# Attention outputs formed with tokens on partitions, in a kernel of linear attention and two expert layers

## The diff under test

The operands of the output matmuls trade places: receivers and masked scores become the stationary side, state and values the moving side. The accumulator then has tokens on partitions and 96 channels as columns for each tile. The copy to `y_ch` and the six transposes are gone. VectorE adds `cur_v` to the accumulator directly, in two instructions of three tiles each, and the waits that named the copies and transposes now name the sums.

```diff
-                if i >= 0:
-                    for g in range(G):
-                        act.wait_ge(s_y, 2 * i + g + 1)
-                        if i >= 1:
-                            act.wait_ge(s_yback, i)
-                        act.activation(y_ch[:, g * TG * P:(g + 1) * TG * P], yps[g][:, 0:TG * P], ACT.Copy).then_inc(s_yev, 1)
...
-            def outputs(i):
+            def outputs(i, g):
                 b, q = i // (H // 2), i % (H // 2)
-                dve.wait_ge(s_yback, i + 1)
+                dve.wait_ge(s_y, 2 * i + g + 1)
                 dve.wait_ge(s_curv, i + 1)
-                dve.tensor_tensor(x_tok[:, b * NT:(b + 1) * NT, 2 * q * D:2 * (q + 1) * D].rearrange("p n (h d) -> p n h d", h=2),
-                                  turn_wk[:, 0:S].rearrange("p (n h c) -> p n h c", h=2, c=64)[:, :, :, 0:D],
-                                  cur_v[:, :, :, :], ALU.add).then_inc(s_yout, 1)
+                n0 = b * NT + g * TG
+                dve.tensor_tensor(x_tok[:, n0:n0 + TG, 2 * q * D:2 * (q + 1) * D],
+                                  yps[g][:, 0:TG * 2 * D].rearrange("p (n c) -> p n c", c=2 * D),
+                                  cur_v[:, g * TG:(g + 1) * TG, :, :].rearrange("p n h d -> p n (h d)"), ALU.add).then_inc(s_yout, 1)
...
-                if n == 0 and i == 1:
-                    pe.wait_ge(s_taken, 4)
-                if n == 0 and i >= 2:
-                    pe.wait_ge(s_yout, i - 1)
+                if n == 0 and i >= 1:
+                    pe.wait_ge(s_taken, 5 * (i - 1) + 4)
...
                 if i >= 1:
-                    pe.wait_ge(s_yev, 2 * i - 1 + g)
+                    pe.wait_ge(s_yout, 2 * i - 1 + g)
                 for n in range(g * TG, (g + 1) * TG):
-                    c = n % TG * P
-                    pe.matmul(yps[g][:, c:c + P], state_diag[q][:, n, :, :].rearrange("p h e -> p (h e)"),
-                              r_tile[q][:, n * P:(n + 1) * P], start=True, stop=False, skip_group_check=True)
+                    c = n % TG * 2 * D
+                    pe.matmul(yps[g][:, c:c + 2 * D], r_tile[q][:, n * P:(n + 1) * P], state_diag[q][:, n, :, 0:D],
+                              start=True, stop=False, skip_group_check=True)
                     for h in two:
-                        mm = pe.matmul(yps[g][64 * h:64 * h + D, c:c + P], v_sb[:, i, h, n, :], scores_sb[g][h][:, n % TG, :],
+                        mm = pe.matmul(yps[g][:, c + h * D:c + (h + 1) * D], scores_sb[g][h][:, n % TG, :], v_sb[:, i, h, n, :],
                                        start=False, stop=True, skip_group_check=True)
                 mm.then_inc(s_y, 1)
-
-            def turn_outputs(i):
-                if i + 1 < PAIRS:
-                    pe.wait_ge(s_taken, 5 * (i + 1) + 4)
-                pe.wait_ge(s_yev, 2 * i + 2)
-                for n in range(NT):
-                    mm = pe.transpose(turn_wk[:, n * P:(n + 1) * P], y_ch[:, n * P:(n + 1) * P], ident[:, :])
-                mm.then_inc(s_yback, 1)
```

More of the change, by code:

```diff
@@ L110, in attention @@
         state_diag = [sb(f"state_diag{i}", [P, NT, 2, 64]) for i in two]
-        y_ch = sb("y_ch", [P, S])
         turn_wk = ps("turn_wk", [P, 1024])
@@ L138, in attention @@
         s_y = sem("s_y")
-        s_yev = sem("s_yev")
-        s_yback = sem("s_yback")
         s_yout = sem("s_yout")
@@ L192, in _ @@
                     if i >= 1:
-                        pool.wait_ge(s_yout, i)
+                        pool.wait_ge(s_yout, 2 * i)
                     pool.tensor_tensor(cur_v[:, :, :, :], v_sb[:, i, :, :, :].rearrange("p h n d -> p n h d"),
@@ L371, in _ @@
                 if i >= 0:
-                    outputs(i)
+                    for g in range(G):
+                        outputs(i, g)
                 if i + 1 < PAIRS:
@@ L489, in _ @@
                     turn_back(i + 1)
-                if main:
-                    turn_outputs(i)
                 if ahead:
```

## The program it belongs to

```python
for t in range(S):
    kt, vt, rt, wt = (k[:, :, t], v[:, :, t], r[:, :, t], w[:, :, t])
    cur = np.einsum('bhd,bhe->bhde', u[None] * kt, vt)
    y[:, :, t] = np.einsum('bhd,bhde->bhe', rt, state + cur)
    state = wt[:, :, :, None] * state + np.einsum('bhd,bhe->bhde', kt, vt)
# x = y with tokens as rows and the 8*48 = 384 channels as columns
# dense layer:  out += P[:, e:e + 1] * (np.maximum(x @ w1[e], 0.0) @ w2[e])   for e in 8 experts
# routed layer: the same product, for each token only the expert of its largest logit
```

## Baseline

| what | before |
| --- | --- |
| median of the timed runs | 1298.12 us |
| span of the profiled execution | 1301.9 us |
| TensorE matmul busy, whole span | 1201.8 us, 92% |
| weight loads busy | 1043.4 us, 80% |
| VectorE / ScalarE / GpSimd busy | 43% / 30% / 27% |
| attention stage | from the start to about 195 us |
| last pair: first instruction of its last copy to `y_ch` | 192.49 us |
| last pair: its output matmuls, at granted clock 0.50 | 184.42 to 192.44 us |
| a score group (half a pair) at granted clock 1.00 / 0.50 | 2.64 us / about 4.2 us |
| three output tiles at granted clock 1.00 | 121.24 to 123.55 us, 0.77 us a tile |

### One profiled run, no edit

The page is one execution under the profiler, slowest core; times in us unless marked ns, Lnnn a source line. Parts: engine busy times, 40 slices in busy tenths (PEclk is TensorE's granted clock), DMA queues, the critical chain, the costliest instruction groups (busy, mean ns, idle before and its releaser), DMA issues. The chain is left out here.

```text
span 1301.9 us, 17853 instructions
## 1 busy us (share of the span) xinstructions
PE 1201.8 (92%) x6758; PEld 1043.4 (80%) x6758; DVE 561.8 (43%) x924; ACT 395.2 (30%) x690; POOL 355.7 (27%) x275
## 2 busy tenths in 40 slices
PE   4998989999999999999999999999999808899997
PEld 3676757999999998999999899999999507777776
DVE  4767635522222222122222222222222428999997
ACT  3333315221221221221221221221111317666664
POOL 2334325210210220220220220120000035676665
PEclk7788869999999999999999999999999959999999
DMA  8211004120020011002002002000000069889881
GB/s 242 73 38 38 2 1 162 53 97 1 1 91 7 1 56 43 1 11 86 1 1 97 2 1 97 1 1 1 1 1 1 0 208 339 280 305 320 303 288 58
DMA packets 66867, 107.69 MB, mean 83 GB/s; under 512 B 16601, under 2 KB 55294, under 8 KB 66800
## 3 DMA queue, kind: packets, MB, share of 16 engines
q1 hardware_dynamic: 64816, 101.96, 23.2%
q0 software_dynamic: 1984, 4.75, 0.9%
HBM read 98.17 MB, written 9.89 MB: 83 GB/s over the span
## 5 line engine op out<-in xcount | busy, mean ns | idle before, releaser
L769 DVE SCALAR_TENSOR_TENSOR h_lo<-hid,h_hi 128x512 fp32r<-128x512 f32 x192 | 132.7, 691 | 572.7 <-ACT h_hi L705 572.7
L705 ACT ACTIVATE h_hi<-hid 128x512 fp32r<-128x512 f32 x192 | 115.0, 599 | 631.2 <-PE hid L819 631.2
L681 POOL TENSOR_TENSOR w_lo<-raw,w_hi 128x384 fp32r<-128x384 f32 x112 | 114.9, 1027 | 554.5 <-ACT w_hi L697 554.5
L832 PE MATMUL acc<-w_hi,h_hi 128*128 128x384 f32 x768 | 260.4, 339 | 0.0
L832 PE MATMUL acc<-w_hi,h_lo 128*128 128x384 f32 x768 | 260.1, 339 | 0.0
L832 PE MATMUL acc<-w_lo,h_hi 128*128 128x384 f32 x768 | 259.4, 338 | 0.0
L819 PE MATMUL hid<-x_hi,w_lo 128*128 128x512 f32 x576 | 227.0, 394 | 0.0
L819 PE MATMUL hid<-x_lo,w_hi 128*128 128x512 f32 x576 | 226.9, 394 | 0.0
L819 PE MATMUL hid<-x_hi,w_hi 128*128 128x512 f32 x576 | 226.2, 393 | 0.4 <-issue 0.4
L832 PEld LDWEIGHTS acc<-w_lo,h_hi 128*128 128x128 f32 x768 | 144.1, 188 | 8.9
L832 PEld LDWEIGHTS acc<-w_hi,h_hi 128*128 128x128 f32 x768 | 144.1, 188 | 8.1
(11 more groups left out here) (233 smaller groups left out, 1397.9 us busy)
## 6 DMA issues: line engine op xcount, KB each, us to landing
raw<-in_moe_w SPq DMA_DIRECT2D x54, 1536.0 KB, 7.7
rows<-filler SPq DMA_DIRECT2D x19, 194.0 KB, 8.6
m_x<-rows SPq DMA_DIRECT2D x19, 194.0 KB, 3.5
raw_w<-in_w SPq DMA_DIRECT2D x8, 288.0 KB, 3.0
raw_r<-in_r SPq DMA_DIRECT2D x8, 288.0 KB, 3.3
raw_k<-in_k SPq DMA_DIRECT2D x8, 288.0 KB, 4.3
v_sb<-in_v SPq DMA_DIRECT2D x16, 144.0 KB, 4.3
out_y<-m_y,m_token POOLq DMA_INDIRECT x19, 6.5
```

Of the source, the lines that this page charges most:

```text
L681: pool.tensor_tensor(lo[q][m][:, a:b], raw[m][:, a:b], hi[q][m][:, a:b].bitcast(F32), ALU.subtract).then_inc(s_wlo, 1)
L705: act.activation(h_hi[st % HB][:, :], hid[st % HB][:, :], ACT.Relu).then_inc(s_hhi, 1)
L769: dve.scalar_tensor_tensor(h_lo[st % HB][:, :], hid[st % HB][:, :], 0.0, h_hi[st % HB][:, :].bitcast(F32), ALU.max, ALU.subtract).then_inc ...
L832: mm = pe.matmul(acc[j][:, 0:DM], a[st % HB][:, j * P:(j + 1) * P], b[q][1][:, f * DM:(f + 1) * DM], start=(f == 0 and x == 0), stop=(f == ...
```

## A guess before measuring

TensorE was taken as nearly the only limit in attention. Low-clock pairs, less savings, added some 15 us and the last pair's end took off about 2.5, giving 1311 us, range 1286 to 1332.

## On the chip

New time over old: 1.0075, so slower.

Over 20 runs each the changed kernel takes a median of 1308.43 us against 1298.07 us before. The ratio is 1.0075, with a 95% interval of 1.0052 to 1.0099. Its runs also spread more: 1298.86 to 1317.84 us, against 1295.08 to 1307.6 us before. The profiled execution of the changed kernel has a span of 1312.4 us, that of the kernel before 1301.9 us, so the two traces differ by 10.5 us and the medians by 10.4.

What follows compares the result with a forecast made beforehand.

Steps and rivals of the forecast that it cites:

- The transposes were not on the path: Before the increments: six output transposes, 1.46 us, removed; increments wait for key rows anyway, TensorE idles about 1.15 us, nothing gained.
- Half the moving columns, little gain: Output matmuls, 384 columns a tile for 768: six weight loads remain, so only 0 to 1.5 us saved a pair.
- The prediction's upper bound: Output matmuls: low-clock tiles near 0.8 us would save 1.5 us in each pair.
- The end of the last pair: Last pair's exposed copy, transposes and sum: one short add replaces them, about 2.5 us less.
- The clock: After the masked-scores wait: without output transposes the rise may not come; increments, current and scores run low, some 15 us more.
- a disturbed pair: Attention pair whose clock does not rise: 2.5 to 6 us more, part regained when other transposes raise the clock.
- The prediction's sum: Attention stage: some 15 us more over six or seven pairs, less savings; last pair about 2.5 us less; forecast 1311 us.
- The rival: Output matmuls: their new form, 128-wide weights loaded for 48 moving columns, is what costs; 1308 to 1316 us with six transposes back.

## Afterwards

### Why the prediction was right: the clock came back later, and little on the path got shorter to pay for it

The main cause of the measured outcome is the granted clock of TensorE. With the six output transposes gone, it stays at 1.2 GHz through work that used to run at 2.4 GHz: its mean from 28 to 190 us fell from 0.76 to 0.64, and the attention stage ends 10.6 us later, as much as the whole program lost (medians 1298.07 and 1308.43 us). In the traces the low stretch of a pair grew from about 7 us to about 17, because the clock now rises only near the end of the twelve transposes of the next pair's receivers and keys. Six transposes of a constant in the same place, whose result nobody reads, brought the clock back to 0.76 and the time to 1297.3 us; three float32 matmuls there brought it to 0.78 and 1295.3 us. The other runs say the same: the median granted clock of the whole execution is 0.947 before (in the runs beside the put-in work), 0.930 in the changed kernel, and 0.942 and 0.948 with the transposes and the matmuls put in; among the 20 runs of the changed kernel the shortest (1298.86 us) had 0.942 and the longest (1317.84 us) 0.919.

The time by itself bears the prediction out only a little: it held slower for 0.53 and faster for 0.38, and its range of 1286 to 1332 us covered both. What bears it out are its steps.

**The transposes were not on the path. Right but for 0.3 us.** The prediction said that the increments wait for the copied key rows anyway, so that the removal of 1.46 us of transposes leaves a hole of about 1.15 us and gains nothing. The hole measured 0.90 us, once in each of seven pairs, and the increments start 2.41 us behind the turned keys instead of 2.73: the transposes had held them up by 0.3 us. The wait of 0.30 us that the prediction read was that of the first weight load, while the transposes' last matmul was still running.

**Half the moving columns, little gain. Right, at the small end.** The output matmuls of a token tile were put at some 0.75 us at the high clock and 0.8 to 1.3 us at the low one. They took 0.67 and 1.28 us, against 0.77 and 1.32 before. Six weight loads of 128 columns set the pace instead of the streaming. The own term shows what such a load costs, since it has twelve of them with only two moving columns each. From its start to the start of the work behind it pass 1.36 us at the high clock (before, 133.01 to 134.37) and 2.58 at the low one (139.20 to 141.78), so 113 and 215 ns a load; six make 0.68 and 1.29 us, as measured. The prediction had taken 125 ns from the 1.50 us of the whole row, which holds the end of the last matmul too, hence its 0.75.

```profile
133.01 1.50 PE L441 MATMUL score<-head_rows,ruk 128*128 128x2 f32 x12
134.37 0.85 PE L390 MATMUL turn_wk<-ident,spread_w 128*128 128x128 f32 x6
...
139.20 2.72 PE L416 MATMUL score<-head_rows,ruk 128*128 128x2 f32 x12
141.78 1.52 PE L365 MATMUL turn_wk<-ident,spread_w 128*128 128x128 f32 x6
```

The Trainium skill, "TensorE: Matmul & The Clock Gate", section "LDWEIGHTS (loading the stationary operand)", says that the load's time goes by its columns and not by its rows; the trace agrees in direction, since the loads of the scores term became wider with the change (128 columns for 48, with 128 rows in both) and lasted longer: four of them show 0.97 us busy at the low clock, four of the old ones 0.24. The prediction's upper bound, a gain of 1.5 us a pair, was far off; the gain was 0.04 us a tile at the low clock and 0.10 at the high one, so at most 0.6 us for the six tiles of a pair.

**The end of the last pair. Right.** The prediction said that one short add in place of the copy, the transposes and the sum saves 2.5 us there. From the last output matmul to the end of the sum it went from 2.9 to 0.5 us, 2.4 us less.

**The clock. Right in direction and size, wrong on what raises it.** The prediction expected that without the output transposes the clock might not rise in front of the increments, the own term and the scores, and priced a disturbed pair at 2.5 to 6 us more. A step is measured here from the moment when VectorE masks the second score group of a pair to the same moment of the next pair. Before, the six steps in the trace took 23.4 us once and then 20.5 to 20.6; after, they took 23.5, 23.3, 22.7, 19.6, 26.5 and 23.3 us. Without the first that is 23.1 us on average, and 2.5 us more a pair, the low end of the price; the step with the low stretch of 34 us took 6 us more, and the one in which the clock stayed high through the hole (19.6 us) 0.9 less. Part of the slowness was hidden: TensorE had waited 1.98 us for the masked scores in front of the second output group, and this wait shrank to 1.0 us at most, because VectorE needs the same 6.8 us from the first masked group to the second in all but the last pair of both traces, however slow TensorE is. What ran slower for good was the rest of the path: increments 1.31 us for 0.79, own term 2.72 for 1.50, a score group 4.18 for 2.64. The prediction said that other transposes would bring the clock back; the trace shows it, near the end of the twelve that turn the next pair's receivers and keys, in five of the pairs. The six steps together took 12.7 us more, and what stands before and behind them, with the shorter end of the last pair, gave 2.1 back. The prediction's sum was 13 us more in all, and 10.4 were measured.

The prediction held twelve back-to-back transposes to be what raises the clock, since nothing else had in the steady pair that it read. That was too narrow: three ordinary float32 matmuls in that place did at least as well, 1295.3 us. And it was too sure: with six transposes put back the clock rose at them in two of seven pairs and stayed low behind them in two others. Nor is it simply that TensorE must not idle: with the own term moved into the hole, TensorE was busy without a break and the clock stayed at 0.50 in a stretch of 8 us; that kernel took 1307.3 us. And the hole alone does not hold the clock down: with the old form of the output matmuls and no transposes, the work behind the hole ran fast in four of seven pairs. The Trainium skill, same page, section "Part 1: The HAM clock gate (the "warmup" mystery)", says that the throttled clock is the default and activity releases it. The traces agree in that each rise out of the low state in the attention stage stands behind work of TensorE, but a full busy row in the profile is not enough for it: in the kernel before, TensorE shows 24.00 of 24 us busy from 24 to 48 us, at 0.50.

```profile
24.00:48.00 24.00, 24.00 (x167) 0.50 0.44 108
```

**The rival, that the new form of the matmuls costs, falls.** With the new form and three matmuls put in, the kernel was faster than before (ratio 0.9963, 0.9939 to 0.9988), and with six transposes put in no slower (0.9983, 0.9949 to 1.0018). With the old form and the copies and transposes out, it took 1309.05 us against 1308.43 with the new form; its ratio to the kernel before, 1.0046 (0.9997 to 1.0095), is less certain.

**What stays open.** The rise is not certain in any version. With the three matmuls put in, the clock stayed at 0.50 behind them in two of the seven pairs (84 to 92 us is one) and was at 1.00 throughout in two others. So it is shown that such work in this place raises the mean clock, not how it does. A pair that ran wholly low took 26.8 us (old form, no transposes), one that ran high 17.6 us (three matmuls put in), from one masked group to the next, so a few such pairs more or fewer could make the spread of 19 us among the runs of the changed kernel. What decides it within a run was not isolated.

### What to carry to other kernels

Before taking work off TensorE, look at what released the instruction behind it: if that was another engine, the removal makes a hole and hardly a gain. Then look at the granted clock around the place; if the clock rises there, the price may be the following work at the lower clock, here 10 us in all, and matmuls that nobody reads can be worth their time, as they were here. Swapping the operands to stream fewer columns pays little where the weight loads then set the pace: here 0.77 us a tile became 0.67.

### What the runs showed of the hardware that was not expected

- A row of full busy share does not tell the clock: with the own term moved early TensorE was busy for 8.00 of 8 us at 0.50, and for 25.88 of 26.78 us at 0.50 with the old matmuls and no transposes.
- Added work made the kernel faster than the one without it: three float32 matmuls a pair, 21 in all, took the median from 1308.4 to 1295.3 us.
- Loads of 128-column weights took 113 ns each at 2.4 GHz and 215 ns at 1.2 GHz where they set the pace; they follow TensorE's clock.
- One TensorE gap of 0.90 us, the same in each pair, stood before fast work in one pair of the changed kernel and in four of seven with the old matmuls, and before slow work in the others: such a gap does not by itself bring the clock down.
